# Decays' squares, q's last piece and prefix sums on GpSimd, with VectorE's factors in PSUM

**Profiler page.** One profiled execution on the slowest core, in us unless ns is written; L12 is line 12 of the kernel. 1 busy time (PEld: TensorE's weight loads), 2 busy tenths in 40 slices (PEclk: granted clock), 3 DMA queues, 4 the chain that ended last, 5 costly groups with the idle time before them and its releaser, 6 DMA issues.

```text
span 596.8 us, 9524 instructions
## 1 busy us (share of the span) xinstructions
PE 510.6 (86%) x3672; PEld 471.0 (79%) x3672; DVE 373.8 (63%) x689; ACT 262.7 (44%) x496; POOL 104.0 (17%) x110
## 2 busy tenths in 40 slices
PE   0019946468999959999999999999999999999998
PEld 0009935358999938999999998888998889988897
DVE  4999999995888676888888775544303243122320
ACT  4935354693323445665776665445202342022210
POOL 2008584001000022118710020500010000100000
PEclk9999986687999967999999999999999999999999
DMA  8991000237957157776998645300000000000001
GB/s 317 355 223 18 1 1 1 82 159 205 225 134 143 49 153 254 250 237 194 270 336 266 238 165 189 107 0 2 14 32 10 0 1 13 27 14 0 1 13 41
DMA packets 63290, 70.69 MB, mean 118 GB/s; under 512 B 34976, under 2 KB 52768, under 8 KB 62736
## 3 DMA queue, kind: packets, MB, share of 16 engines
q1 hardware_dynamic: 57392, 59.87, 34.5%
q0 software_dynamic: 2880, 7.30, 4.1%
q10 hardware_dynamic: 2976, 2.96, 1.5%
HBM read 55.89 MB, written 14.22 MB: 117 GB/s over the span
## 4 chain that ended last, share of the span: by engine, by line
PE 71%; DVE 22%; DMA 2%; issue 2%; ACT 2%; SPq 0%; ACTq 0%; DVEq 0%; POOLq 0%
PE twin L1713 29%; PE pair L1799 13%; PE twin L1755 10%; PE bank L1713 4%; DVE arena L939 2%; DVE arena L1036 2%; DVE arena L938 2%; DVE pair L1038 2%; PE twin L1599 2%; DVE arena L1020 2%; PE bank L1580 1%; DVE arena L960 1%; DMA arena<-in_a_im_dram 1%; PE twin L1554 1%; PE bank L1554 1%
## 5 line engine op out<-in xcount | busy, mean ns | idle before, releaser
L1459 DVE TENSOR_TENSOR HF<-arena,twin 128x512 f32<-128x512 f32 x36 | 24.8, 688 | 94.6 <-PE twin L1713 94.6
L1713 PE MATMUL twin<-XNT,WG 128*128 128x512 f32 x324 | 79.5, 390 | 0.3 <-DVE XNT L1363 0.3
L1713 PE MATMUL twin<-XNT,WV 128*128 128x512 f32 x324 | 79.3, 389 | 0.0
L1799 PE MATMUL pair<-WO,HT 128*128 128x384 f32 x432 | 76.0, 335 | 0.0
L1799 PEld LDWEIGHTS pair<-WO,HT 128*128 128x128 f32 x432 | 75.0, 188 | 0.2
L898 ACT ACTIVATE arena<-twin 128x512 f32<-128x512 f32 x36 | 21.5, 598 | 121.5 <-PE twin L1713 121.4
L1713 PEld LDWEIGHTS twin<-XNT,WG 128*128 128x128 f32 x324 | 60.7, 188 | 13.1 <-DVE XNT L1363 0.6
L1713 PEld LDWEIGHTS twin<-XNT,WV 128*128 128x128 f32 x324 | 60.8, 188 | 12.7
L1755 PE MATMUL twin<-W,HT 128*128 128x384 f32 (+1 forms) x384 | 69.2, 338 | 0.0
L1755 PEld LDWEIGHTS twin<-W,HT 128*128 128x128 f32 (+1 forms) x384 | 66.3, 181 | 0.2
L1505 PE MATMUL bank<-ident,arena 96*104 96x96 f32 x64 | 13.8, 372 | 44.3 <-DMA arena<-in_moe_w_gate_dram 42.5
(11 more groups left out here) (223 smaller groups left out, 973.0 us busy)
## 6 DMA issues: line engine op xcount, KB each, us to landing
S<-in_moe_w_dram SPq DMA_DIRECT2D x32, 768.0 KB, 5.5
kh_scratch<-arena SPq DMA_DIRECT2D x4, 1152.0 KB, 4.2
arena<-kh_scratch SPq DMA_DIRECT2D x6, 576.0 KB, 5.6
arena<-decay_scratch SPq DMA_DIRECT2D x14, 192.0 KB, 5.4
arena<-in_a_re_dram SPq DMA_DIRECT2D x4, 576.0 KB, 7.3
arena<-in_a_im_dram SPq DMA_DIRECT2D x4, 576.0 KB, 8.7
arena<-in_q_dram SPq DMA_DIRECT2D x4, 576.0 KB, 13.7
arena<-in_k_dram SPq DMA_DIRECT2D x4, 576.0 KB, 16.8
```

The source lines that it names most:

```text
L1459: dve.tensor_tensor(HF[:, f % 2, :], SG[:, f % 2, :], bank[4 + f % 2][:, 0:TB], ALU.mult)\
L1713: last = pe.matmul(to, l, r, start=(n == 0), stop=(n == len(steps) - 1))
L1799: last = pe.matmul(bank[6 + n % 2][:, 0:DM], h2(f, a)[:, t * P:(t + 1) * P], WO[:, b, f, :], start=(f == 0 and k == 0), stop=(f == FT2 - 1 ...
```

**Timings so far.**

| what | value |
|---|---|
| median of 3 runs | 596.03 us (595.77 to 596.98) |
| profiled execution, its own time | 598.54 us |
| its span | 596.8 us |
| busy PE / VectorE / ScalarE / GpSimd | 86% / 63% / 44% / 17% |
| chain that ended last | PE 71%, VectorE 22%, DMA 2%, ScalarE 2% |
| granted TensorE clock, mean | 0.957 |

**Task.**

```python
# gated scan: B=2, H=8, S=768, D=48
mag = sqrt(a_re*a_re + a_im*a_im)
scale = minimum(mag, 0.999) / (mag + 1e-6)
a_n = (a_re*scale, a_im*scale)
for t in range(S):
    state = a_n[t] * state + outer(k[t], v[t])     # complex decay, real k and v
    y[t] = q[t] @ real(state)
# top-1 mixture of experts: 1536 tokens, 384 wide, 8 experts of 1024, capacity 384
# RMS norm and gated MLP: 384 -> 1536 -> 384
```

**Modification.**

- The squares of piece 1 move from ScalarE to VectorE. The squares and sums of pieces 2 and 3 move to GpSimd, from VectorE and ScalarE. ScalarE adds the small constant as the root's bias and writes the rough factor to PSUM, where VectorE refines and uses it. ScalarE changes its table set for each piece.
- q's last piece is scaled by GpSimd, and all four sums of prefix squares are made there. The sharpened inverse lies in PSUM. There are three buffers for the squares, one of them over q's first two pieces.
- Transposes go round five banks instead of six, and the transpose for the least end magnitude takes one of their slots.

```diff
-        TMP = region(27648, 2, 2, PW)
+        TMP = [region(at, 2, PW) for at in (23040, 27648, 29952)]
+        TMP.append(TMP[1])
...
+        wide_bank = ctx.enter_context(nc.psum_tensor("wide_bank", [P, 6, 512], fp32))
...
+        inverse = wide_bank[:, 3:6, :].rearrange("p k w -> p (k w)")[:, 0:PW]
+        factor = [wide_bank[:, 3 * i:3 * i + 3, :].rearrange("p k w -> p (k w)")[:, 0:PW] for i in range(2)]
...
+        INV_TURN = (1, 0, 2, 3)
+        MIN_SLOT = NG - NG // NPC
+        Q_SLOT = [g if g < MIN_SLOT else g + 1 for g in range(NG)]
+        K_SLOT = [NG + 1 + g for g in range(NG)]
...
# GpSimd
+            pool.wait_ge(s["norm2_ready"], 3)
+            for n, p in enumerate(range(2, NPC)):
+                pool.wait_ge(a_loaded[p], 32)
+                for half in range(2):
+                    x = RAW[:, half, p * PS:(p + 1) * PS, :]
+                    pool.tensor_tensor(MAG[:, p, half].rearrange("p (i d) -> p i d", d=D), x, x, ALU.mult)\
+                        .then_inc(s["norm2_summed"], 1)
+                pool.wait_ge(s["norm2_summed"], 3 * n + 2)
+                pool.tensor_tensor(MAG[:, p, 0], MAG[:, p, 0], MAG[:, p, 1], ALU.add).then_inc(s["norm2_summed"], 1)
...
+            scale_q(0)
+            scale_q(1)
+            inv_sum(1)
+            inv_sum(0)
+            scale_q(2)
+            inv_sum(2)
+            pool.wait_ge(s["sharpened"], 1)
+            scale_q(3)
+            pool.wait_ge(s["sharpened"], 5)
+            inv_sum(3)
...
# ScalarE
+            def estimate(p):
                 act.wait_ge(s["log_done"], p + 1)
-                act.activation(MAG[:, p, 0], MAG[:, p, 0], ACT.Exp, scale=-1.0).then_inc(s["mag_inverse"], 1)
+                if p >= 2:
+                    act.wait_ge(s["a_scaled"], p - 1)
+                act.activation(factor[p % 2], MAG[:, p, 0], ACT.Exp, scale=-1.0).then_inc(s["mag_inverse"], 1)
...
-            squares(1)
-            magnitude(0)
-            inverses((0,))
-            act.preload_act_table_set("sqrt_and_others")
-            magnitude(1)
-            magnitude(2)
-            inverses((1, 2))
-            squares(3)
-            act.preload_act_table_set("sqrt_and_others")
-            magnitude(3)
-            inverses((3,))
+            for p in range(NPC):
+                if p >= 1:
+                    act.preload_act_table_set("sqrt_and_others")
+                magnitude(p)
+                act.preload_act_table_set("natural_log_exp_and_others")
+                log(p)
+                estimate(p)
...
+            q_piece(0)
+            inv_squares(1)
             inv_squares(0)
-            inv_squares(1)
-            q_piece(0)
-            for p in range(2):
+            q_piece(1)
+            inv_squares(2)
+            for p in (1, 0):
                 inv_log(p)
                 inv_estimate(p)
-            q_piece(1)
-            inv_squares(2)
             q_piece(2)
             inv_log(2)
             inv_estimate(2)
             q_piece(3)
+            inv_squares(3)
...
# VectorE
             def scale_a(p):
-                u, m, t = MAG[:, p, 0], MAG[:, p, 1], MAG[:, p, 2]
+                u, m, t = factor[p % 2], MAG[:, p, 1], MAG[:, p, 2]
...
-            for p in range(NPC - 1):
-                norm2(p)
-            scale_a(0)
-            scale_a(1)
-            norm2(NPC - 1)
-            scale_a(2)
-            scale_a(3)
+            dve.memset(floor2_bias[:], TINY).then_inc(s["norm2_ready"], 1)
+            for p in range(2):
+                squares(p)
+                dve.tensor_tensor(MAG[:, p, 0], MAG[:, p, 0], MAG[:, p, 1], ALU.add).then_inc(s["norm2_ready"], 1)
+            for p in range(NPC):
+                scale_a(p)
...
             def sharpen(p):
-                u, w = TMP[:, p % 2, 0], TMP[:, p % 2, 1]
-                dve.wait_ge(s["inv_ready"], p + 1)
-                refine(w, u, u, FLOOR if p < 2 else 0.0)
+                x, w = TMP[p][:, 0], TMP[p][:, 1]
+                dve.wait_ge(s["inv_ready"], INV_TURN[p] + 1)
+                if p >= 1:
+                    dve.wait_ge(s["k_scaled"], p)
+                dve.scalar_tensor_tensor(out=inverse, in0=x, scalar=FLOOR, in1=w, op0=ALU.add, op1=ALU.mult)\
+                   .then_inc(s["sharpened"], 1)
+                dve.wait_ge(s["sharpened"], 2 * p + 1)
+                dve.scalar_tensor_tensor(out=inverse, in0=inverse, scalar=2.0, in1=w, op0=ALU.subtract, op1=ALU.mult,
+                                         reverse0=True).then_inc(s["sharpened"], 1)
...
             finish_piece(3)
-            sharpen(0)
-            scale_k(0)
-            scale_q(3)
-            inv_sum(2)
...
-            sharpen(1)
-            scale_k(1)
-            sharpen(2)
-            inv_sum(3)
-            scale_k(2)
+            sharpen(0)
+            scale_k(0)
...
+            for p in range(1, NPC - 1):
+                sharpen(p)
+                scale_k(p)
             sharpen(3)
             scale_k(3, halves=2)
```

More of the change, by code:

```diff
@@ L226, in gated_scan_moe_glu_kernel @@
         floor_bias = sb("floor_bias", [P, 1])
+        floor2_bias = sb("floor2_bias", [P, 1])
         early = sb("early", [P, 1])
@@ L280, in gated_scan_moe_glu_kernel @@
         bank = [ctx.enter_context(nc.psum_tensor(f"bank{i}", [P, 512], fp32)) for i in range(2)]
-        twin = [ctx.enter_context(nc.psum_tensor(f"twin{i}", [P, 2, 512], fp32)) for i in range(2)]
-        pair = ctx.enter_context(nc.psum_tensor("pair", [P, 2, 512], fp32))
-        bank += [t[:, i, :] for t in twin + [pair] for i in range(2)]
+        wide_bank = ctx.enter_context(nc.psum_tensor("wide_bank", [P, 6, 512], fp32))
+        bank += [wide_bank[:, i, :] for i in range(6)]
+        twin = [wide_bank[:, 2 * i:2 * i + 2, :] for i in range(2)]
+        pair = wide_bank[:, 4:6, :]
+        inverse = wide_bank[:, 3:6, :].rearrange("p k w -> p (k w)")[:, 0:PW]
+        factor = [wide_bank[:, 3 * i:3 * i + 3, :].rearrange("p k w -> p (k w)")[:, 0:PW] for i in range(2)]
         DV = 34
         x_at = [t.rearrange("p k w -> p (k w)")[:, 0:2 * NB * DV].rearrange("p (n r d) -> p n r d", n=NB, r=2)
-                for t in (twin[0][:], twin[1][:], pair[:])]
+                for t in (twin[0], twin[1], pair)]
         by_block = A.rearrange("p (n j) r d -> p n j r d", j=JB)
-        names = """consts_ready y_cleared v_loaded v_turned v_evac v_scored v_ready small_loaded squares_ready norm2_ready mag_ready log_done mag_inverse vec_chain
+        names = """consts_ready y_cleared v_loaded v_turned v_evac v_scored v_ready small_loaded norm2_ready norm2_summed mag_ready log_done mag_inverse vec_chain
             inv_summed inv_ready
-            a_scaled prefix_prod prefix_done block_end x_put rest_done q_scaled q_scaled_last k_half k_scaled inv_squares q_turned q_evac k_turned k_evac k_evac_late
+            a_scaled prefix_prod prefix_done block_end x_put rest_done q_scaled sharpened k_half k_scaled inv_squares q_turned q_evac k_turned k_evac k_evac_late
             ends_ready ends_stored min_ready min_turned safe_ready
@@ L498, in _, with scale_q @@
                 pool.wait_ge(s["rest_done"], 4 * j + 4)
-            for p in range(NPC - 1):
+            def scale_q(p):
                 rows = slice(p * PS, (p + 1) * PS)
@@ L505, in _, with inv_sum @@
                                    ALU.mult).then_inc(s["q_scaled"], 1)
-                if p < 2:
-                    pool.wait_ge(s["inv_squares"], 2 * p + 2)
-                    pool.tensor_tensor(TMP[:, p, 0], TMP[:, p, 0], TMP[:, p, 1], ALU.add).then_inc(s["inv_summed"], 1)
+            def inv_sum(p):
+                pool.wait_ge(s["inv_squares"], 2 * INV_TURN[p] + 2)
+                pool.tensor_tensor(TMP[p][:, 0], TMP[p][:, 0], TMP[p][:, 1], ALU.add)\
+                    .then_inc(s["inv_summed"], 1)
+            scale_q(0)
[8 more added lines that the diff above has]
+            inv_sum(3)
             pool.wait_ge(s["k_scaled"], NPC)
@@ L611, in magnitude @@
             def magnitude(p):
-                act.wait_ge(s["norm2_ready"], p + 1)
-                act.activation(MAG[:, p, 1], MAG[:, p, 0], ACT.Sqrt).then_inc(s["mag_ready"], 1)
+                if p < 2:
+                    act.wait_ge(s["norm2_ready"], p + 2)
+                else:
+                    act.wait_ge(s["norm2_summed"], 3 * (p - 1))
+                act.activation(MAG[:, p, 1], MAG[:, p, 0], ACT.Sqrt, bias=floor2_bias[:, 0:1]).then_inc(s["mag_ready"], 1)
             def log(p):
@@ L617, in log @@
                 act.activation(MAG[:, p, 0], MAG[:, p, 1], ACT.Ln, bias=tiny_bias[:, 0:1]).then_inc(s["log_done"], 1)
-            def inverse(p):
+            def estimate(p):
                 act.wait_ge(s["log_done"], p + 1)
-                act.activation(MAG[:, p, 0], MAG[:, p, 0], ACT.Exp, scale=-1.0).then_inc(s["mag_inverse"], 1)
+                if p >= 2:
+                    act.wait_ge(s["a_scaled"], p - 1)
```

(121 more changed lines are left out.)

**After the run.** The edit saved 1.3% of the run time.

| | before | after |
|---|---|---|
| median of 4 runs, us | 596.50 (595.77 to 597.34) | 588.93 (587.98 to 590.00) |
| ratio, 95% interval | | 0.9867 (0.9848 to 0.9886) |
| span of the profiled execution, us | 596.8 | 588.2 |
| busy VectorE / ScalarE / GpSimd, us | 373.8 / 262.7 / 104.0 | 366.8 / 262.4 / 127.9 |

What follows compares the result with a forecast made beforehand. Up to the first scores, about 141 us in, a nearly gapless VectorE chain was taken as the bound; 3.5 + 5.2 = 8.7 us, less 0.7 for two tight hand-overs, gave 588.0 us, range 586.0 to 591.0.

Steps and rivals of the forecast that it cites:

- First stage, 3.5 us: Up to the end of scaling: piece 0's factor 2.2 us sooner, piece 3's sum (1.35 us) off VectorE; gain 3.5 us.
- GpSimd's passes of 2.64 us each, piece 3 summed at 30.4, almost no slack: First stage: three GpSimd passes a piece from about 14.5; piece 3's factor there at 35.3, VectorE wants it at 35.6.
- Key stage, 5.2 us: VectorE loses the scaling of q's last piece, 2.55 us, and two sums of 1.35 us: 5.2 us gained.
- Two tight hand-overs, 0.7 us taken off: Allowance of 0.7 us for GpSimd and ScalarE delivering piece 3 barely in time, in the first and key stages.
- Five transpose banks at no cost: Transposes on PE: five banks instead of six should cost nothing, since PE is paced by its inputs.
- Behind the first scores all should shift: After the first scores, about 141 us in, everything was expected to move earlier with the gain.
- The way to slower: GpSimd slowed beside VectorE, 606 us: First stage: GpSimd at 2.2 times the sum's rate despite a PSUM operand, squares ending near 49 us; slower given 0.03.

**Why the prediction held, and where a step of it missed.**

**The main cause.** From its first scaling pass to its last pass on k (17.7 to 136.3 us before) VectorE works without a wait, and the change shortened that chain: 3.4 us in the first stage, where the first factor comes 2.1 us sooner and a sum leaves, and 4.5 us in the key stage, where the scaling of q's last piece and two sums leave, by the profiled executions. Both reach the end. With the first stage alone put back the kernel took 592.95 us (0.9926 of before), with the first stage alone changed 594.04 (0.994); the two shares, 0.74% and 0.60%, sum to 1.34%, and the whole change measured 1.33%.

**The condition it rests on.** GpSimd can do this work beside VectorE only because one operand of VectorE's passes lies in PSUM. With the factors in SBUF the kernel took 600.79 us (1.0055 of before), with the sharpened inverse in SBUF 596.53 (0.9996). Both kernels do the same arithmetic with the same split between engines; the second also waits once more, at no cost. It is the inputs that matter: in the changed kernel the first pass of a piece writes SBUF, has one input in PSUM, and took 1.35 us beside GpSimd's squares. The Trainium skill says in "SBUF — State Buffer", sections "Who interferes with whom" and "Summary: rules for kernel authors", that VectorE with two SBUF inputs contends with a GpSimd instruction that reads SBUF, and that the one that comes second is blocked fully until the first is done. The traces agree: VectorE's pass of 1.37 us lasted 6.08 beside GpSimd's scaling of q, and ended 1.2 us behind it.

**Step by step.**

- *First stage, 3.5 us.* Right: 3.40. The factor of piece 0 was forecast for 15.5 and used at 15.65, which is 2.06 us earlier; the sum of piece 3 left the chain, worth 1.27 us from start to start, and VectorE did not wait again.
- *GpSimd's passes of 2.64 us each, piece 3 summed at 30.4, almost no slack.* Mis-sized. A square, which reads one operand twice, took 2.11 us, only the sum of two operands 2.6. Forecast for 30.4, piece 3 was summed at 28.44, and its factor had 1.07 us to spare. ScalarE's own sequence of table loads, not GpSimd, then set when the factor came: its root began at 29.53.
- *Key stage, 5.2 us.* The direction was right, the size 4.5 us. By the starts of what followed them, the scaling of q's last piece and the two sums took 2.47 + 1.26 + 1.28 = 5.01 us, as the end of one instruction overlaps the start of the next. And with one PSUM buffer for the inverse, the program lets a piece start only when the one before it is done: from the start of a piece's last pass to the next piece's first it was 2.47 us before (118.61 to 121.08) and is 2.65 after (118.93 to 121.58). That is 0.18 us more at two of the three hand-overs; at the first, three small operations lie between and nothing is lost. The three passes of a piece ahead of its last add 0.01 to 0.05 us, 0.13 in sum. 5.01 - 0.35 - 0.13 = 4.5. With the inverse in SBUF and the same wait kept, the hand-over took 2.66 us, so it goes with the wait and not with PSUM; no run takes the wait out.
- *Two tight hand-overs, 0.7 us taken off.* Neither wait occurred in the first stage's piece 3, nor in the key stage's: the inverse for piece 3 was ready at 121.36 and VectorE took it at 121.58. The sum less the allowance, 8.0 us, met the 7.94 at the end of k by luck: the overlap of instructions, which the forecast had counted as gain, and the hand-over between pieces cost about what was taken off for waits that did not come.
- *Five transpose banks at no cost.* VectorE's chain shows no such cost: it waits for nothing between 15.7 and 128 us. No run changes the banks alone, and what they did to TensorE's order of work is not separated.
- *Behind the first scores all should shift.* Right but for two effects that were not forecast and almost cancel. TensorE turned the last piece faster (eight transposes in 1.04 us instead of 1.94), so the masks came 9.8 us earlier. Its granted clock there was 0.93 instead of 0.50, after work without a gap instead of 2.71 us idle; it comes with the new key stage (with that part alone the first mask follows the end of k by 4.18 us, with the first stage alone by 6.29, as before). Then the first state product waited 1.24 us for the decays' load, which the program issues behind the load of k's first part, and so behind the store of k's last piece. In sum 0.7 us more than VectorE's 7.94, and the span is 8.6 us shorter.
- *The way to slower: GpSimd slowed beside VectorE, 606 us.* It did not happen with one operand in PSUM: all four squares took 2.11 us and the passes 1.35 to 1.37. The forecast took its price, 3.37 us for a pair of products, from the one place in the kernel before where both inputs of VectorE's products beside it lie in SBUF (VectorE's product took 1.73 us there; the changed kernel still has that place, at 3.38 us). From the next block on one of them lies in PSUM, and the same pair took 1.79 us and VectorE's product 1.00. So the trace of the kernel before spoke against this way already. In the kernel where it did happen, the price was 1.9% of the time, about 11 us, and VectorE paid most of it: its scaling grew by 11.1 us and GpSimd's work by 6.5.
- *588.0 us in 586.0 to 591.0.* Measured 588.93. The profiled executions differ by 8.6 us and the medians by 7.6; the interval of the ratio, 6.8 to 9.1 us, holds both. The runs do not say which is nearer.

**What to carry to other kernels.**

Where VectorE is a gapless chain, ask which operands its passes read beside the work that moves to GpSimd. Here the move paid only with at most one input of them in SBUF: putting a temporary in PSUM did that at almost no cost in pass time (1.36 and 1.37 us), and leaving it in SBUF took back all of the gain or more. Count what is removed by the starts of the instructions that follow, and charge a single temporary buffer with the overlap that its wait forbids between pieces. After such a shift look for the next wait in line, here the store of k and the load of the decays queued behind it. As the trace reads, still faster transposes would not start the state product sooner, and issuing the decays' load ahead of k's would be the next thing to try; no run here does it.

**What the runs showed of the hardware beyond the forecast.**

- GpSimd's product of a tensor with itself took 2.11 us for 128x1152 fp32, the sum of two tensors 2.62. No run separates the single operand from the operation.
- With both of VectorE's inputs in SBUF both engines lose, by turns of whole instructions: VectorE's passes of 1.36 us became 2.37, 3.15 and 3.65, GpSimd's squares of 2.11 up to 4.42.
- Six passes of VectorE with a PSUM operand stood beside GpSimd's work in the first stage, and none was longer than 1.36 us for 1152 elements.
